# Grouped tiles of the expert layer: three groups of 128 rows to a tile, remainders in twos, entries from one table through SyncE

**Profiler page.** The page is one execution under the profiler, slowest core; times in us unless marked ns, Lnnn a source line. Parts: engine busy times, 40 slices in busy tenths (PEclk is TensorE's granted clock), DMA queues, the critical chain, the costliest instruction groups (busy, mean ns, idle before and its releaser), DMA issues.

```text
span 931.2 us, 20056 instructions
## 1 busy us (share of the span) xinstructions
PE 890.4 (96%) x7114; PEld 869.9 (93%) x7115; DVE 440.1 (47%) x992; ACT 256.8 (28%) x462; POOL 405.0 (43%) x406
## 2 busy tenths in 40 slices
PE   3799999999999999999899999999999999999996
PEld 2799999998999899998899999999999999999996
DVE  7565363736554464736443462352625334252322
ACT  1242232222222132234314241231414231241211
POOL 5343544426263554433444454353444345244343
PEclk9699999999999999999999999999999999999999
DMA  7675222122122221022114512415133152522132
GB/s 180 154 244 168 60 61 61 48 64 56 40 65 62 62 52 36 2 95 86 44 35 171 188 41 63 166 50 185 56 120 133 52 186 86 182 57 81 27 85 63
DMA packets 94982, 85.40 MB, mean 92 GB/s; under 512 B 51994, under 2 KB 84450, under 8 KB 94912
## 3 DMA queue, kind: packets, MB, share of 16 engines
q1 hardware_dynamic: 68784, 31.92, 13.4%
q0 software_dynamic: 12096, 25.69, 9.0%
q10 hardware_dynamic: 14032, 26.84, 8.1%
HBM read 69.55 MB, written 21.15 MB: 97 GB/s over the span
## 4 chain that ended last, share of the span: by engine, by line
PE 47%; DMA 3%; issue 2%; POOL 1%; ACT 1%; DVE 1%; another core or an unknown queue 0%; POOLq 0%; ACTq 0%; DVEq 0%; SPq 0%
PE ps L1289 15%; PE ps L1290 15%; PE ps L1291 15%; PE ps L1328 2%; DMA xg<-x_rows,ent 2%; DMA ent<-lists 1%; DMA e_raw<-ew 0%; POOL xg L553 0%; DMA prev<-out,ent 0%; DVE w1l L898 0%; POOL prev L569 0%; POOLq L87 0%; ACT xgh L1116 0%; ACT L1091 0%
## 5 line engine op out<-in xcount | busy, mean ns | idle before, releaser
L1289 PE MATMUL ps<-xgh,w1h 128*128 128x256 f32 (+1 forms) x648 | 183.4, 283 | 1.5 <-DVE xgl L964 1.1
L1290 PE MATMUL ps<-xgl,w1h 128*128 128x256 f32 (+1 forms) x648 | 183.4, 283 | 1.3 <-issue 1.1
L1291 PE MATMUL ps<-xgh,w1l 128*128 128x256 f32 (+1 forms) x648 | 183.4, 283 | 0.1
L1289 PE MATMUL ps<-yh,wh 128*128 128x384 f32 x432 | 149.9, 347 | 6.0 <-ACT hmax L1077 2.3
L1167 ACT ACTIVATE gh<-ps 128x512 fp32r<-128x512 f32 x108 | 64.3, 598 | 319.3 <-PE ps L1291 276.8
L1290 PE MATMUL ps<-yl,wh 128*128 128x384 f32 x432 | 146.1, 338 | 0.3 <-issue 0.3
L1291 PE MATMUL ps<-yh,wl 128*128 128x384 f32 x432 | 146.1, 338 | 0.0
L1289 PE MATMUL ps<-w2h,gh 128*128 128x384 f32 x408 | 138.7, 340 | 0.0
L1290 PE MATMUL ps<-w2l,gh 128*128 128x384 f32 x408 | 136.4, 334 | 0.0
L1291 PE MATMUL ps<-w2h,gl 128*128 128x384 f32 x408 | 136.4, 334 | 0.0
L969 DVE SCALAR_TENSOR_TENSOR gl<-ps,gh 128x512 fp32r<-128x512 f32 x108 | 73.2, 690 | 121.8 <-ACT gh L1167 114.4
(11 more groups left out here) (170 smaller groups left out, 1552.4 us busy)
## 6 DMA issues: line engine op xcount, KB each, us to landing
ew_raw<-ew ACTq DMA_DIRECT2D x28, 768.0 KB
v_sb<-vN SPq DMA_DIRECT2D x24, 192.0 KB, 3.0
wraw<-moe_w SPq DMA_DIRECT2D x8, 576.0 KB, 6.0
out<-zrow SPq DMA_DIRECT2D x1, 4608.0 KB, 17.7
x_rows<-x_sb ACTq DMA_DIRECT2D x8, 576.0 KB
kn_sb<-kN SPq DMA_DIRECT2D x20, 192.0 KB, 2.8
k_raw<-kT SPq DMA_DIRECT2D x48, 72.0 KB, 1.9
r_raw<-rT SPq DMA_DIRECT2D x48, 72.0 KB, 2.0
```

The costliest lines, as they stand in the source:

```text
L1289: pe.matmul(o, ah, bh, start=start, stop=False)
L1290: pe.matmul(o, ah, bl, start=False, stop=False)
L1291: return pe.matmul(o, al, bh, start=False, stop=stop)
```

**Timings so far.**

| What | Before |
|---|---|
| median of 3 runs | 934.51 us |
| the profiled execution, its own time | 933.35 us |
| its span, first to last instruction | 931.2 us |
| mean granted TensorE clock | 0.986 |
| TensorE matmuls busy | 890.4 us, 96% |
| VectorE, ScalarE, GpSimd busy | 440.1, 256.8, 405.0 us |
| first product of the expert layer, each of three passes | x648 in all, 24 to a tile |
| second product, each of three passes | x408 in all, 8 to a group of 128 rows |

**Task.**

```python
x = attention(r, k, v, w, u)                       # (3072, 384)
h = maximum(maximum(x @ w1, x @ w2), x @ w3)       # 384 -> 768
x = h @ w_out                                      # 768 -> 384
noisy = x @ w_gate + log1p(exp(x @ w_noise)) * noise
top2, top2_w = the two best experts of each token, softmax of the two
for e in range(8):
    for k in range(2):
        mask = top2[:, k] == e
        h = maximum(x[mask] @ w1[e], 0.0)          # 384 -> 1024
        out[mask] += top2_w[mask, k, None] * (h @ w2[e])
```

**Modification.** A tile is now three groups of 128 rows (384 entries). An expert's groups are packed in tiles of three, with one or two tiles of two groups at its end where the number isn't a multiple of three; an expert with a single group takes a tile of two. The two early tiles stay at 256 rows. Each slice of 384 columns of the first product takes a bank of its own, four banks in turn; the third group of the second product goes to the bank of the first. The plan gets a table with the position of each tile's first two groups and of its third in the lists, where tiles of two have a blank block as their third; SyncE reads it and loads the entries of all tiles, those for gathering and those for scattering, which ScalarE loaded before. The three parts of a tile's turned rows go through banks 6, 7 and 0.

```diff
-T = 256
+T = 384
 TS = T // P
+ET = 256
+ETS = ET // P
...
-PACK = 32
+PACK = 64
 EMPTY = 24
 EARLY = 2
+GMAX = (NTOK * 2 // P + NE + 2 * NE) // TS
+NTILE = GMAX + 2
 SKIP = 65535
+TURN = (6, 7, 0)
...
-        lists = nc.dram_tensor("lists", (NE * NTOK, 4), I32, kind="Internal").ap()
+        all_lists = nc.dram_tensor("lists", (NE * NTOK + P, 4), I32, kind="Internal").ap()
+        lists, blank = all_lists[0:NE * NTOK, :], all_lists[NE * NTOK:NE * NTOK + P, :]
...
-            def load_entries(first, n, m0):
-                with sp.Fori(0, n) as t:
-                    sp.wait_ge(xg_in, 32 * (m0 + t + EARLY))
-                    sp.dma_start(ent[:, :, :], lists[bass.ds(first + t * T, T), :].rearrange("(s p) w -> p s w", p=P)
-                                 ).then_inc(entG_in, 16)
-            def expert_plan(e):
-                return (sp.value_load(plan[0:1, 0, bass.ds(e, 1)], min_val=1, max_val=NTOK // T),
-                        sp.value_load(plan[0:1, 1, bass.ds(e, 1)], min_val=0, max_val=GMAX),
-                        sp.value_load(plan[0:1, 4, bass.ds(e, 1)], min_val=0, max_val=(NE - 1) * NTOK))
+            def load_entries(m, to, signal):
+                first = sp.value_load(tile_at[0:1, 0, bass.ds(m, 1)], min_val=0, max_val=NE * NTOK - ET)
+                third = sp.value_load(tile_at[0:1, 1, bass.ds(m, 1)], min_val=0, max_val=NE * NTOK)
+                sp.dma_start(to[:, 0:ETS, :], all_lists[bass.ds(first, ET), :].rearrange("(s p) w -> p s w", p=P)).then_inc(signal, 16)
+                sp.dma_start(to[:, ETS:TS, :], all_lists[bass.ds(third, P), :].rearrange("(s p) w -> p s w", p=P)).then_inc(signal, 16)
 
             sp.wait_ge(plan_ok, 1)
...
+            ng = sp.value_load(plan[0:1, 1, NE:NE + 1], min_val=NE, max_val=GMAX)
+            for m in range(2):
+                sp.wait_ge(xg_in, 32 * EARLY + 48 * m)
+                load_entries(m, ent, entG_in)
+            with sp.Fori(0, ng) as m:
+                sp.wait_ge(scattered, LEAD + m + 1)
+                load_entries(m, ent2, entS_in)
+                sp.wait_ge(xg_in, 32 * EARLY + 48 * (m + 2))
+                load_entries(m + 2, ent, entG_in)
...
+                rows = LEAD + ETS * EARLY + TS * m
+                pool.wait_ge(row_ok, rows)
                 pool.sem_inc(passed, 1)
                 pool.memset(prev[:, :, :], 0.0).then_inc(prev_clear, 1)
-                pool.wait_ge(rows_out, 32 * g)
+                pool.wait_ge(rows_out, 32 * EARLY + 48 * m)
                 pool.sem_inc(scattered, 1)
                 pool.wait_ge(prev_clear, m + 2)
-                pool.wait_ge(entS_in, 16 * (m + 1))
+                pool.wait_ge(entS_in, 32 * (m + 1))
...
+                own(dve.tensor_scalar(tiles, halves, 2, None, ALU.add))
+                own.settle()
+                own(dve.tensor_scalar(tiles, tiles, 21846, None, ALU.mult))
+                own.settle()
+                own(dve.tensor_scalar(tiles, tiles, 16, None, ALU.arith_shift_right))
+                own.settle()
+                own(dve.scalar_tensor_tensor(packed, tiles, TS, halves, ALU.mult, ALU.subtract))
+                own.settle()
+                own(dve.tensor_tensor(packed, packed, tiles, ALU.min))
+                own.settle()
+                own(dve.tensor_tensor(full, tiles, packed, ALU.subtract))
+                own.settle()
+                own(dve.scalar_tensor_tensor(packed, full, 4, packed, ALU.mult, ALU.add))
                 for e in range(NE):
                     own(dve.tensor_tensor(plan[:, 1, e + 1:e + 2], plan[:, 1, e:e + 1], plan[:, 0, e:e + 1], ALU.add))
                     own.settle()
-                own(dve.scalar_tensor_tensor(packed, before, PACK, halves, ALU.mult, ALU.add))
+                own(dve.scalar_tensor_tensor(packed, before, PACK, packed, ALU.mult, ALU.add))
...
+                m0_f, n_f, first_f, full_f = (plan_f[:, n, 0:NE] for n in range(4))
+                for n, row in ((0, before), (1, tiles), (2, first), (3, full)):
+                    own(dve.tensor_copy(plan_f[:, n, 0:NE], row))
+                own.settle()
+                t, inside, at, third, over = (spread[:, n] for n in range(5))
+                def of_expert(row):
+                    return row.rearrange("p (e a) -> p e a", a=1).to_broadcast([P, NE, NTILE])
+                own(dve.tensor_tensor(t, tile_f[:, 0, :].rearrange("p (a m) -> p a m", a=1).to_broadcast([P, NE, NTILE]),
+                                      of_expert(m0_f), ALU.subtract))
+                own.settle()
+                own(dve.tensor_tensor(inside, t, of_expert(n_f), ALU.is_lt))
+                own(dve.tensor_scalar(third, t, 0.0, None, ALU.is_ge))
+                own(dve.tensor_tensor(over, t, of_expert(full_f), ALU.subtract))
+                own.settle()
+                own(dve.tensor_tensor(inside, inside, third, ALU.mult))
+                own(dve.tensor_scalar(at, over, 0.0, None, ALU.max))
+                own(dve.tensor_scalar(over, over, 0.0, None, ALU.is_ge))
+                own.settle()
+                own(dve.scalar_tensor_tensor(at, t, float(TS), at, ALU.mult, ALU.subtract))
+                own.settle()
+                own(dve.scalar_tensor_tensor(at, at, float(P), of_expert(first_f), ALU.mult, ALU.add))
+                own.settle()
+                own(dve.tensor_scalar(third, at, -1.0, float(NE * NTOK - ET), ALU.mult, ALU.add))
+                own.settle()
+                own(dve.tensor_tensor(third, third, over, ALU.mult))
+                own.settle()
+                own(dve.scalar_tensor_tensor(third, at, float(ET), third, ALU.add, ALU.add))
+                own.settle()
+                own(dve.tensor_tensor(at, at, inside, ALU.mult))
+                own(dve.tensor_tensor(third, third, inside, ALU.mult))
+                own.settle()
+                for n, row in enumerate((at, third)):
+                    own(dve.tensor_reduce(tile_f[:, n, :], row.rearrange("p e m -> p m e"), AX.X, ALU.add))
+                own.settle()
+                own(dve.tensor_copy(tile_at[:, :, :], tile_f[:, :, :]))
...
+                for k in range(KD):
+                    dve.wait_ge(xgh_ok, KD * g + k + 1)
+                    dve.tensor_tensor(xgl[:, k, :], ps[TURN[k]][:, 0:T], xgh[:, k, :].bitcast(F32), ALU.subtract).then_inc(xgl_ok, 1)
...
+            def low_rows(g, f):
+                dve.wait_ge(gh_ok, F2T * g + f + 1)
+                dve.scalar_tensor_tensor(gl[:, f, :], ps[f % 4][:, 0:T], 0.0, gh[:, f, :].bitcast(F32), ALU.max, ALU.subtract
+                                         ).then_inc(gl_ok, 1)
...
-                        split_low(e + 1, 1 - par, s * NPE // TS, NPE // TS, ew_raw, 0)
+                        split_low(e + 1, 1 - par, s + min(s, 1), 2 if s == 0 else 1, ew_raw, 0)
...
+            def high_rows(g, f):
+                act.wait_ge(g_mm, F2T * g + f + 1)
+                act.activation(gh[:, f, :], ps[f % 4][:, 0:T], ACT.Relu).then_inc(gh_ok, 1)
...
-                act.wait_ge(scattered, LEAD + m + 1)
-                act.dma_start(ent2[:, :, :], lists[bass.ds(first + t * T, T), :].rearrange("(s p) w -> p s w", p=P)
-                              ).then_inc(entS_in, 16)
...
+            def turn_rows(m):
+                pe.wait_ge(xg_in, 32 * EARLY + 48 * (m + 1))
+                pe.wait_ge(xgl_ok, KD * (m + EARLY))
+                pe.wait_ge(gl_ok, LEAD + F2T * (m + EARLY - 1) + 5 if isinstance(m, int) else F2T * m + LEAD + F2T * (EARLY - 1) + 5)
                 for k in range(KD):
                     for s in range(TS):
-                        mm = pe.transpose(ps[6 + k // 2][:, (k % 2) * T + s * P:(k % 2) * T + (s + 1) * P],
-                                          xg[:, s, k * P:(k + 1) * P], ident[:, :])
+                        mm = pe.transpose(ps[TURN[k]][:, s * P:(s + 1) * P], xg[:, s, k * P:(k + 1) * P], ident[:, :])
...
+            def second_product(par, s, f):
                 tok = slice(s * P, (s + 1) * P)
-                return three_pass(ps[4 + s][:, 0:DM], gh[:, f, tok], gl[:, f, tok], w2h[par][:, f * DM:(f + 1) * DM],
+                return three_pass(ps[4 + s % 2][:, 0:DM], gh[:, f, tok], gl[:, f, tok], w2h[par][:, f * DM:(f + 1) * DM],
...
-            def tile(g, e, par, halves):
+            def tile(m, e, par, halves):
 
                 width = halves * P
+                low = F2T * m + LEAD + F2T * EARLY
+                rows = TS * m + LEAD + ETS * EARLY
                 pe.wait_ge(ewl_ok, NPE * (e + 1))
-                pe.wait_ge(xgl_ok, 2 * (g + 1))
-                pe.wait_ge(gl_ok, LEAD + 4 * g)
+                pe.wait_ge(xgl_ok, KD * (m + EARLY + 1))
                 for f in range(F2T):
-                    first_product(g, par, f, width)
-                turn_rows(g + 1)
-                pe.wait_ge(row_ok, LEAD + TS * g)
+                    pe.wait_ge(gl_ok, F2T * m + LEAD + F2T * EARLY + f - 3)
```

(65 more changed lines are left out.)

138 lines of the change are left out of this document (69 added, 69 removed).

**Effect.** Run time went down by 1.1%.

The changed kernel takes 923.71 us (915.42 to 929.37, 8 runs) where the kernel before takes 932.72 us (8 runs of the same comparison): a ratio of 0.9887, 95% interval 0.9856 to 0.9917, 1.1% faster. The ratio leaves out executions in a slower state (more than 1.5% above the fastest of the same kernel), here the profiled one, so it is not quite the quotient of the two medians (0.9903). The forecast was 916.5 us, with a range up to 924. The profiled execution took 929.37 us, the longest of the eight, so its rows show where time can be lost, and not how often.

What follows compares the result with a forecast made beforehand. TensorE's matmul starts were taken to bound the expert layer: 429 us before, 410 us after, about 19 us removed, less 1 to 2 us for the plan, net -17 to -18 us. Forecast 916.5 us, range 911 to 924.

Steps and rivals of the forecast that it cites:

- The rates forecast from the kernel before: Expert layer's matmuls: 0.119 us at 256 columns, 0.174 at 384; a tile of three 26.0 us, of two 17.9.
- the half-empty tiles: Expert layer: three tiles holding one group, about 13.1 us each before, go away; 13 us of the saving.
- wider matmuls: Expert layer: 384-column matmuls in place of 256-column ones save some 4 us.
- a remote case in which every tile loses: Late first rows cost 1.5 us in each of 17 tiles, plan's 5 us exposed: about 946 us; slower given 0.03.
- The plan's cost: Before the first planned tile: some fourteen more dependent VectorE steps, estimated 5 us, 1 to 2 us charged.
- The gather waits: TensorE's waits for gathered rows in the expert layer vanish behind longer tiles, saving 2 to 3 us.

**Why the prediction was right in direction and in range, and too high in the gain.**

**What made the kernel faster: fewer and fuller tiles.** The prediction counted the planned groups of 128 rows of the eight experts as 3, 7, 6, 6, 6, 6, 7, 6, which turns 22 tiles of two and 3 of one into 13 of three and 4 of two. That the measured time lay in the forecast range was luck in part: the median of 923.71 us is 0.3 us inside the upper end of 924, and the later medians of the same kernel on two other chips were 925.15 and 927.49 us. The counts bear the packing out: each pass of the first product went from 648 matmuls to 456, with the second product unchanged at 408. The rates forecast from the kernel before held too: a tile of three takes 25.97 us from turn to turn (26.0 forecast), a tile of two 17.94 us (17.9 forecast). From the two profiles, with waits and clock taken out, the shape saves 16.7 us, where the forecast had 13 us from the half-empty tiles and 4 us from wider matmuls. With nearly all waits taken away by three edits together (a bank of its own for the third group, the table of tile positions made later, and weight loads of one partition in 128, which leave out most of the weights), the stretch from the first planned turn to the end took 420.1 us against 440.1 us before.

**The step that failed: nothing was set against the saving but 1 to 2 us for the plan, so the net gain came out at 17 to 18 us.** The measured gain is 1.1%, about 10.5 us (ratio 0.9887; 9.0 us between the medians). The prediction had rightly seen the danger, that the first row product of a tile comes late and the third group's bank waits for it, but had it only as a remote case in which every tile loses. The sum itself had no term for it. In fact single places are lost, and all losses together eat two fifths to a half of the gain. The third group's second product overwrites the bank of the first, so TensorE may go on only when VectorE has computed the first group's row, one group's product (24 x 0.174 = 4.2 us) after the first group's is complete; before the change that row had until the second product of the next tile, more than 13 us. With a bank of its own for the third group, the kernel went from 927.49 to 922.6 us on one chip (ratios to before 0.9917 and 0.9867), and from 0.9895 to 0.9821 between two others. With the new bank and the old wait kept it took 928.95 us (0.9933), and the intervals of these two, 0.9845 to 0.9888 and 0.9911 to 0.9955, don't touch. So it is this wait, and not the bank itself, that costs: 5 to 6 us on the chip where all three ran, about half of the 10 us by which the changed kernel fell short there. The profiles of the three show no such stop, so how it comes to 5 to 6 us, and what the other half is, stays open.

**Why the row is late.** Two things take up the 4.2 us. One is VectorE's own order: in the first tile of each of the experts 0 to 6 it splits two pieces of the next expert's weights (3.4 us) ahead of the first row, and in an undisturbed tile of this kind the row is ready only 0.14 us before the third group wants its bank, against 3.3 us where there is no split. All four waits for a row that the profiles show (2.5 to 3.2 us) fell in such tiles. No run moved the split, so what it costs in time is not shown. The other is the chain of transfers. A row product needs the tile's earlier results, which need the scatters of the tile before, which stand in GpSimd's order behind the gather of a later tile, which needs entries. SyncE loads those entries late, after the scatter of an earlier tile, and at the end of expert 1 this load of a few KB took 9.25 us beside a weight load of 3 MB, against about 1.6 us elsewhere. That happened when it was issued 1.8 us behind the weights: in three profiles GpSimd then sat idle for 6.1 us and TensorE waited 2.5 to 2.8 us for the row. Issued 1.0 us ahead of them, in another profile of the same kernel, it held nothing up, and issued 1.8 us behind weight loads cut to one partition it didn't either. The Trainium skill, "DMA: Bandwidth & Descriptors", section "Issuing engines are not separate DMA queues", says that transfers started by ScalarE, SyncE and GpSimd run interleaved on the same 16 DMA engines; the trace agrees, since SyncE's entry load took 9.25 us beside ScalarE's weight load, though another engine had started it. But removing this one encounter didn't bring the time back (0.9873 with small weight loads, 0.9895 with nothing changed, overlapping intervals), and neither did reordering SyncE's loads (0.9932): the wait for the row then stood in the first planned tile, 3.2 us. Relieving the deadline changed the time clear of noise (0.9867 against 0.9933), and relieving one cause of lateness did not.

**A stop can cost more than its own length.** The prediction priced a wait at its duration. After the wait of 2.5 us the granted clock was 0.71 and 0.86 in the next two stretches of 4 us, which is another 1.7 us of matmul time, and about the same after each of the three other stops of 2.0 to 2.7 us in this profile (6.7 us in all). It is not so behind every stop: in a second profile of the same kernel the row wait of 2.7 us was followed by a granted clock of 1.00. The Trainium skill, "TensorE: Matmul & The Clock Gate", section "HAM oscillation — how this bites in real kernels", describes a TensorE that idles for a transfer and takes up work again at the lower of its two clock levels; the first profile agrees with it at four stops, and the second profile's stop of 2.7 us at the full clock does not.

**The plan's cost was seen, and sized somewhat low.** Its end on VectorE moved from 474.0 to 481.6 us, 7.6 us later where the prediction estimated 5. In the profiles of the changed kernel TensorE waits 2.4 to 2.7 us for the first planned tile's rows, and the drop of the clock near it costs up to 1.7 us more; charged were 1 to 2 us. With the table computed later that wait was gone and the kernel took 923.65 us (0.9879 against 0.9895): at most a few us, and not told apart from none.

**The loads by SyncE were not tried by themselves.** The gather waits that the prediction booked as 2 to 3 us saved (two of 1.2 us behind short tiles before) are gone from the loop. Longer tiles would explain it, but no run separates them from the new loads. In the first two planned tiles the changed kernel's profile has larger ones instead, 2.7 and 2.0 us.

**What stays open.** TensorE pauses 2.6 to 3.0 us at the first matmul of expert 3, near 640 to 650 us, in five of the eight profiles of kernels with full weight loads and in neither of the two with small ones. No semaphore releases it. That it is the fetch of the loop's code, slowed by the weight load, is only a guess: it wasn't tried by itself. How often the row wait occurs in an execution is open too, and so is whether the ratios of the same kernel, which differ by 0.002 to 0.005 from chip to chip with overlapping intervals, differ by more than noise. Part of the spread arises before the expert layer's plan is in use: in two profiles of the kernel with the new bank the first planned turn starts at 488.7 and at 498.6 us.

**What to carry to other kernels.**

When a tile grows, count the deadlines that it shortens, not only the work that it saves: a bank that is used twice within one tile ties the matmuls to a helper engine's chain of transfers, and a bank that is idle at that moment unties them. Look for slack that is nearly gone (here 0.14 us) also where a profile shows no wait, and for what the helper engine does just before it. Price each possible stop with a low clock behind it (here up to 1.7 us on top of 2.5), and judge by a comparison of many executions: single profiles of two kernels whose ratios to before were 0.9895 and 0.9821 took the same time in the stretch that matters (430.8 and 431.2 us).

**What the runs showed of the hardware that was not expected.**

- A load of small entries (4 KB and 2 KB) that was issued 1.85 us behind the first of 3 MB of weights took 9.25 us, and about 1.6 us without them. It landed at 593.0 us, when the DMA rate had fallen from 395 GB/s (588 to 591 us) to 97 GB/s (591 to 594 us), that is, with the end of the weights.
- A 128-column matmul of this kind costs nearly as much as a 256-column one (before the change a tile of one group was only 0.6 us shorter in its first product, 16.97 against 17.61 us from turn to turn), while 384 columns cost 0.174 us against 0.119: fuller tiles are won mainly by leaving out the half-empty ones.
- The changed kernel's executions spread over 14 us (915.42 to 929.37, or 10 without the longest) where the kernel before spreads over 7 (928.78 to 935.54).
